# The first chunk's loads, TensorE's loop head and the rounding of w_out, moved

## The chip, the cores and the metric

The kernel runs on one core of one Trainium2 chip. A core has TensorE (matmuls into PSUM), VectorE, ScalarE and GpSimd (elementwise work; GpSimd does not read PSUM), and SyncE, which here issues nearly all DMAs. The engines run their own instruction streams and wait for one another on semaphores. The metric is the device time of one execution in microseconds, lower is better.

## The reference

All in float32, with batch 4, 8 heads, 768 positions, head size 48 (so 3072 tokens of 384):

```python
for t in range(S):                                   # linear attention with a decayed state
    y[:, :, t] = einsum('bhd,bhde->bhe', rt, state + einsum('bhd,bhe->bhde', u[None] * kt, vt))
    state = w[None, :, :, None] * state + einsum('bhd,bhe->bhde', kt, vt)
# soft mixture of 8 experts, 4 slots each
logits = x @ phi                                     # 3072 x 32
slot_input = softmax(logits, over tokens).T @ x
slot_out[e] = relu(slot_input[e] @ w1[e]) @ w2[e]    # 384 -> 1024 -> 384
x = softmax(logits, over slots) @ slot_out
# a dense layer
h = x @ w_in                                         # 384 -> 2048
out = relu(h) ** 2 @ w_out                           # 2048 -> 384
```

## The kernel before

The program is one hand-written stream for each engine. The order on an engine is the order of the code, and every dependence between engines is a semaphore wait (`wait_ge`). TensorE's stream says what happens when:

- **Start** (0 to 13 us). GpSimd makes the identity and masks (`chained`, a semaphore `const_step` counts them), VectorE the powers of the decay, ScalarE clears PSUM and SBUF (`clear`). TensorE runs a warm-up of `WARM` matmuls (L1050), transposes the first two units' keys (L926) and makes the first scores (L934), and then waits for phi, for constants and for cleared tiles before its loop (L1058 to L1060).
- **The loop over chunks** (L1061, 13 to 125 us). The 768 positions are 6 chunks of 128; a chunk has four units, one for each pair of heads (`hp`), over all four batches. A unit on TensorE is: its state (L944, `unit_state`), the next unit's scores (L934), the output (L961 and L966), the transposes of the keys two units on (L926), transposes of x (L952). The first unit of a chunk also makes the slot logits of the chunk before (L991, `slot_logits`), the second gathers x into the slots (L998). TensorE's, VectorE's, ScalarE's and GpSimd's parts of it are `chunk`, `mask_scores`, `second_queries`, `times_keys` and others.
- **SyncE's loads**, one queue, in the order of issue. A unit takes `load_rows` (r and k, 384 KB, into rk, L324) two units ahead, `load_vals` (v, 192 KB, L328) and one half of an expert's first weights (`load_w1`, 768 KB, L332; later `load_w2`). They wait for buffers only: vals for the output four units back (`y_mm`), rows for the queries read from that buffer (`q_done`).
- **The experts** (125 to 154 us): L1110, L1134.
- **The gate** (154 to 180 us): from the experts' output to the last stage. TensorE transposes the mixing weights of 24 tiles in six groups (`turn_mix`, L1121), computes slot_out times w_in (L1155, into wide[2]), ScalarE and VectorE split the product in a rounded part and the rest (gin_hi L639, gin_lo L879), four pairs of matmuls spread it (L1164, L1165) and ScalarE and VectorE copy it out (gin, L644 and L884). w_out is split in the same way, in `PIECES` = 8 pieces: w_hi is the rounded piece, w_lo the rest. Pieces 0 to 3 (`EARLY`) are done by ScalarE (`round_w_out`, L636) and VectorE (`rest_of_w_out`, L875), pieces 4 to 7 by GpSimd (L486, L488).
- **The last stage** (to 397 us): for each of 6 groups of 4 tiles, 16 steps f: `hidden` (h = gin x mix, L1170), relu and square on ScalarE (L662, L665), square and remainder on VectorE (L901, L906), `output` (12 matmuls, L1190). In the first group `output` also waits for w_out's piece f / 2.

## Time and profile before

| | us |
|---|---|
| median of 3 runs | 401.67 |
| lowest, highest | 397.98, 409.40 |
| the profiled execution | 401.77 |
| its span, first to last instruction | 400.06 |
| TensorE busy in it (matmuls) | 372.7 (93%) |
| VectorE, ScalarE, GpSimd busy | 240.3, 201.6, 76.0 |

The profile's second part cuts the span in 40 slices of 10 us; PEclk is the clock that TensorE was granted, in tenths of full speed. The chain that ended last is followed back from the last instruction; "issue" in it is time in which an engine waited for nothing that the profile shows. A timeline has start, length, engine, line, operation, output and inputs, and in brackets the idle time before it with what ended it.

### The profile page before, as it was taken

To read this page: it belongs to the slowest core of one execution; us is meant where nothing else is said; L and a number is where in the kernel's file an instruction comes from. 1 tells how busy PE (TensorE), PEld (TensorE's weight loads), DVE (VectorE), ACT (ScalarE), POOL (GpSimd) and SP (SyncE) were. 2 spreads that over 40 slices of the span, in tenths; PEclk is the share of its full clock that TensorE was granted. 3 is DMA by queue.
4 is the path that set the end of the run, shared out by engine and by line. 5 is a ranking of instruction groups with operands and counts; after the bars stand their busy time and mean duration, and the time that the engine had idled before them with its cause. 6 is when DMAs were issued, how large, how long until landed. Compare 5 with 4: busy or idle time off the path is not lost.

```text
span 400.1 us, 12955 instructions
## 1 busy us (share of the span) xinstructions
PE 372.7 (93%) x5254; PEld 334.4 (84%) x5254; DVE 240.3 (60%) x421; ACT 201.6 (50%) x375; POOL 76.0 (19%) x91
## 2 busy tenths in 40 slices
PE   6776999999998999579999999999999999999997
PEld 5655888888886235369999999999999999999996
DVE  8424567677775811685656666665765575566562
ACT  7322565565643223635556546545645565555552
POOL 7723465454520300930000000000000000000000
PEclk9889899999999999959999999999999999999999
DMA  8959699999954999100002000200100020002002
GB/s 198 314 155 270 192 330 303 300 298 300 301 208 161 389 426 384 60 0 0 2 2 79 0 2 0 79 0 0 59 19 0 0 79 0 0 0 80 0 0 80
DMA packets 17941, 50.72 MB, mean 127 GB/s; under 512 B 2944, under 2 KB 11136, under 8 KB 17536
## 3 DMA queue, kind: packets, MB, share of 16 engines
q1 hardware_dynamic: 17520, 50.44, 38.9%
q8 instruction: 13, 0.21, 0.2%
q10 hardware_dynamic: 400, 0.00, 0.1%
q14 instruction: 8, 0.07, 0.1%
HBM read 45.71 MB, written 4.72 MB: 126 GB/s over the span
## 4 chain that ended last, share of the span: by engine, by line
PE 89%; issue 4%; DVE 3%; DMA 2%; SPq 1%; ACT 0%; DVEq 0%; ACTq 0%
PE out_ps L1190 50%; PE score_ps L934 6%; PE h_ps L1170 5%; PE inc_ps L944 4%; PE y_ps L966 3%; PE turn_ps L926 3%; PE y_ps L961 3%; PE wide L1110 3%; PE wide L1134 3%; PE x_ps L952 2%; PE inc_ps L991 2%; DMA phi_sb<-in_phi 2%; PE inc_ps L998 1%; DVE act_lo L906 1%; DVE acc L784 1%
## 5 line engine op out<-in xcount | busy, mean ns | idle before, releaser
L1190 PE MATMUL out_ps<-w_hi,act_hi 128*128 128x384 f32 x384 | 130.1, 339 | 4.3 <-DVE act_lo L906 4.3
L1190 PE MATMUL out_ps<-w_lo,act_hi 128*128 128x384 f32 x384 | 130.4, 339 | 0.0
L1190 PE MATMUL out_ps<-w_hi,act_lo 128*128 128x384 f32 x384 | 129.6, 337 | 0.0
L901 DVE TENSOR_TENSOR act<-relu_h 128x512 f32<-128x512 f32 x96 | 67.4, 702 | 78.2 <-ACT relu_h L662 78.2
L662 ACT ACTIVATE relu_h<-h_ps 128x512 f32<-128x512 f32 x96 | 57.5, 599 | 98.7 <-PE h_ps L1170 97.6
L1190 PEld LDWEIGHTS out_ps<-w_hi,act_hi 128*128 128x128 f32 x384 | 73.0, 190 | 5.2 <-ACT act_hi L665 3.0
L1190 PEld LDWEIGHTS out_ps<-w_lo,act_hi 128*128 128x128 f32 x384 | 73.0, 190 | 3.9
L1190 PEld LDWEIGHTS out_ps<-w_hi,act_lo 128*128 128x128 f32 x384 | 73.1, 190 | 0.0
L906 DVE TENSOR_TENSOR act_lo<-act,act_hi 128x512 fp32r<-128x512 f32 x96 | 68.4, 712 | 4.6 <-ACT act_hi L665 1.0
L665 ACT ACTIVATE act_hi<-relu_h 128x512 fp32r<-128x512 f32 x96 | 60.8, 633 | 3.8
L1170 PE MATMUL h_ps<-mix_t,gin 128*128 (+1 forms) x96 | 37.8, 396 | 0.4 <-DVE gin L884 0.4
L439 POOL TENSOR_TENSOR queries<-rk,powers 112x512 f32<-112x512 f32 x22 | 26.2, 1189 | 35.8 <-PE y_ps L966 35.8
L934 PE MATMUL score_ps<-queries,keys 64*64 64x128 f32 (+1 forms) x800 | 31.0, 287 | 0.0
L431 POOL TENSOR_TENSOR keys<-rk,powers 112x512 f32<-112x512 f32 x22 | 26.4, 1200 | 15.1 <-DMA rk<-in_rk_t 11.1
L524 ACT ACTIVATE keys_n<-turn_ps 128x448 f32<-128x448 f32 x24 | 13.1, 544 | 31.2 <-PE turn_ps L926 31.0
L934 PEld LDWEIGHTS score_ps<-queries,keys 64*64 64x64 f32 (+1 forms) x800 | 24.9, 142 | 0.2 <-ACT queries L511 0.2
L944 PE MATMUL inc_ps<-vals,keys_n 64*64 64x48 f32 (+1 forms) x768 | 17.1, 224 | 5.8 <-issue 2.4
L764 DVE COPY_PREDICATED scores<-strict,score_ps 128x512 f32<-128x512 uint32 x24 | 17.7, 739 | 7.5 <-PE score_ps L934 7.5
L966 PE MATMUL y_ps<-queries,state_b 48*48 48x64 f32 (+1 forms) x384 | 21.8, 224 | 0.4 <-issue 0.4
L944 PEld LDWEIGHTS inc_ps<-vals,keys_n 64*64 64x64 f32 (+1 forms) x768 | 14.9, 137 | 7.9 <-issue 7.3
L736 DVE COPY x_t<-y_ps 112x256 f32<-112x256 f32 x24 | 10.2, 423 | 18.1 <-PE y_ps L966 18.1
L966 PE MATMUL y_ps<-queries,state_a 64*48 64x64 f32 (+1 forms) x384 | 20.9, 225 | 0.0
(161 smaller groups left out, 438.6 us busy)
## 6 DMA issues: line engine op xcount, KB each, us to landing
w_sb<-in_w SPq DMA_DIRECT2D x16, 768.0 KB, 7.5
rk<-in_rk_t SPq DMA_DIRECT2D x24, 384.0 KB, 7.9
w_room<-in_w SPq DMA_DIRECT2D x8, 768.0 KB, 6.9
vals<-in_rkv_n SPq DMA_DIRECT2D x24, 192.0 KB, 5.6
out_dram<-y_sb SPq DMA_DIRECT2D x5, 768.0 KB, 3.5
w_early<-in_w SPq DMA_DIRECT2D x4, 768.0 KB, 11.0
w_w<-in_w SPq DMA_DIRECT2D x4, 768.0 KB, 7.7
w_in_sb<-in_w_in SPq DMA_DIRECT2D x3, 1024.0 KB, 13.8
```

What stands on the lines that cost most here:

```text
L431: nc.gpsimd.tensor_tensor(keys[hp][0:PAIR], rk[0:PAIR, hp, 1], powers[0:PAIR, 1, hp, 1:P + 1].unsqueeze(1).broadcast_to([PAIR, B, P]), ALU ...
L439: nc.gpsimd.tensor_tensor(queries[0:PAIR, hp // 2, hp % 2], rk[0:PAIR, hp, 0].rearrange("p b (j t) -> p b j t", t=SUB), powers[0:PAIR, 0, ...
L662: nc.scalar.activation(relu_h[f % 2][:, :], h_ps[f % 4][:, :], ACT.Relu).then_inc(relu_done, 1)
L665: nc.scalar.activation(act_hi[f % 4][:, :], relu_h[f % 2][:, :], ACT.Square).then_inc(act_hi_done, 1)
L764: nc.vector.copy_predicated(into, strict[:, :].unsqueeze(1).broadcast_to([P, 2 * B, SUB]), parts[:, :, 0]).then_inc(mask_half, 1)
L901: nc.vector.tensor_tensor(act[f % 2][:, :], relu_h[f % 2][:, :], relu_h[f % 2][:, :], ALU.mult).then_inc(act_done, 1)
L906: nc.vector.tensor_tensor(act_lo[f % 4][:, :], act[f % 2][:, :], act_hi[f % 4][:, :].bitcast(F32), ALU.subtract).then_inc(act_lo_done, 1)
L934: last = nc.tensor.matmul(score_ps[SUBS[j], BANK * h + P * b:BANK * h + P * (b + 1)], keys[hp][KEY_ROWS[h], b, SUBS[j]], queries[KEY_ROWS[ ...
L944: last = nc.tensor.matmul(inc_ps[KEY_ROWS[h], BANK * j + D * b:BANK * j + D * (b + 1)], keys_n[hp % 2][SUBS[j], b, KEY_ROWS[h]], vals[hp][ ...
L966: return nc.tensor.matmul(into_y(j, h ^ (b % 2), b), state, queries[KEY_ROWS[h], hp // 2, hp % 2, b, j], start=False, stop=False, skip_gro ...
L1170: nc.tensor.matmul(h_ps[f % 4][:, :], gin[:, P * f:P * (f + 1)], mix_t[:, bass.ds(g * B, B), :], start=True, stop=True).then_inc(h_mm, 1)
L1190: last = nc.tensor.matmul(out_ps[t][:, 0:DM], a[f % 4][:, tok], w[:, f], start=(f == 0 and i == 0), stop=(f == NF - 1 and i == 2))
```

## The change

At the start, GpSimd and no longer VectorE clears the first 16 rows of rk[0] and rk[1]; VectorE clears x_sb, ones, acc only after the first mask and ScalarE x_t only after the first two units' queries; the warm-up has 8 instead of 14 matmuls. SyncE waits, after six units' rows and four units' vals, for the fourth unit's state (`inc_mm` at 4) before it issues anything more; within a turn vals now go ahead of rows, and w1 comes one expert later in the order. In the gate, `turn_mix` of groups 3 to 5 goes behind the projection, the roundings of pieces 0 to 2 ahead of gin_hi, all eight pieces to ScalarE and VectorE, and the buffers w_hi, w_lo, gin and the PSUM banks of the transposes and of the spread are laid elsewhere. `EARLY` is 3 and counts the pieces that are rounded ahead of gin_hi.

```diff
--- before.py
+++ after.py
...
-EARLY = 4
-W1_FIRST = 2
-WARM = 14
+EARLY = 3
+WARM = 8
...
-    gin = place("gin", [P, FF], F32R, at=w2_early_at)
-
-    w_hi = place("w_hi", [P, NF, DM], F32R, at=room_at)
-    w_lo = place("w_lo", [P, NF, DM], F32R, at=place.end)
-    assert place.end <= late_at
...
+    gin = place("gin", [P, FF], F32R, at=room_at)
+
+
+    w_hi = place("w_hi", [P, NF, DM], F32R, at=w2_early_at)
+    assert place.end <= room_at
+    w_lo = place("w_lo", [P, NF, DM], F32R, at=w_out_at)
...
-        spread = [wide[3][:, 0:BANK], wide[3][:, BANK:2 * BANK], wide[2][:, BANK:2 * BANK], wide[1][:, BANK:2 * BANK]]
+        mix_ps = [wide[3][:, 0:BANK], wide[3][:, BANK:2 * BANK], wide[2][:, BANK:2 * BANK]]
+        spread = [wide[0][:, BANK:2 * BANK], wide[1][:, 0:BANK], wide[1][:, BANK:2 * BANK], wide[2][:, 0:BANK]]
...
             load_rows(0, 0)
             load_rows(0, 1)
+            load_vals(0, 0)
+            load_rows(0, 2)
+            load_vals(0, 1)
+            load_rows(0, 3)
+            sp.wait_ge(cleared, 2)
+            for odd in range(2):
+                for half, rows in enumerate(HEAD_ROWS):
+                    sp.dma_start(phi_sb[odd][rows], phi.rearrange("(a h d) s -> h d a s", h=2, d=D)[half ^ odd]
+                                 ).then_inc(phi_in, 16)
+            load_rows(1, 0)
+            load_vals(0, 2)
+            load_rows(1, 1)
+            load_vals(0, 3)
+            sp.wait_ge(inc_mm, HP)
+            for hp in range(2):
+                load_vals(1, hp)
+                load_rows(1, hp + 2)
+            for half in range(2):
+                load_w1(0, half)
+            for hp in range(2, HP):
+                load_vals(1, hp)
+                load_rows(*later(1, hp, 2))
+                load_w1(1, hp - 2)
+            with sp.Fori(2, CH - 1) as c:
+                for hp in range(HP):
+                    load_vals(c, hp)
+                    load_rows(*later(c, hp, 2))
+                    load_w1(2 * c - 2 + hp // 2, hp % 2)
             for hp in range(HP):
-                load_rows(*later(0, hp, 2))
-                load_vals(0, hp)
-                if hp == 1:
-                    sp.wait_ge(cleared, 2)
-                    for odd in range(2):
-                        for half, rows in enumerate(HEAD_ROWS):
-                            sp.dma_start(phi_sb[odd][rows], phi.rearrange("(a h d) s -> h d a s", h=2, d=D)[half ^ odd]
-                                         ).then_inc(phi_in, 16)
-                if hp >= W1_FIRST:
-                    load_w1(0, hp - W1_FIRST)
-            with sp.Fori(1, CH - 2) as c:
-                for hp in range(HP):
-                    load_rows(*later(c, hp, 2))
-                    load_vals(c, hp)
-                    load_w1(2 * c - 1 + hp // 2, hp % 2)
-            for hp in range(HP):
-                load_rows(*later(CH - 2, hp, 2))
-                load_vals(CH - 2, hp)
-                if hp < W1_FIRST:
-                    load_w1(E - 1, hp)
-                else:
-                    load_w2(0, hp - W1_FIRST)
-            for hp in range(HP):
+                load_vals(CH - 1, hp)
                 if hp + 2 < HP:
                     load_rows(CH - 1, hp + 2)
-                load_vals(CH - 1, hp)
-                if hp < W1_FIRST:
-                    load_w2(1, hp)
+                load_w2(hp // 2, hp % 2)
...
             chained(nc.gpsimd.affine_select(out=ident[:, :], in_=ident[:, :], compare_op=ALU.not_equal, fill=1.0,
                                             base=0, pattern=[[-1, P]], channel_multiplier=1))
+            for hp in range(2):
+                nc.gpsimd.memset(rk[0:GAP, hp], 0.0).then_inc(rk_cleared, 1)
...
-            pool.wait_ge(slot_out_mm, 1)
-            for i in range(EARLY, PIECES):
-                part = slice(NF // PIECES * i, NF // PIECES * (i + 1))
-                pool.wait_ge(w_out_in[i], 16)
-                nc.gpsimd.tensor_copy(w_hi[:, part], w_out_sb[:, part]).then_inc(w_round, 1)
-                pool.wait_ge(w_round, i - EARLY + 1)
-                nc.gpsimd.tensor_tensor(w_lo[:, part], w_out_sb[:, part], w_hi[:, part].bitcast(F32),
-                                        ALU.subtract).then_inc(w_parts, 1)
...
-            clear(x_t[:, :, :, :].rearrange("p a b t -> p (a b t)"), HP * B * P).then_inc(x_cleared, 1)
             copy_keys(0, 0)
             second_queries(0, 0)
             copy_keys(0, 1)
             second_queries(0, 1)
+            clear(x_t[:, :, :, :].rearrange("p a b t -> p (a b t)"), HP * B * P).then_inc(x_cleared, 1)
...
             sc.wait_ge(slot_out_mm, 1)
             for g in range(GROUPS):
                 last = nc.scalar.activation(slot_out[:, g, 0:DM], wide[g][:, 0:DM], ACT.Copy)
             last.then_inc(slot_out_done, 1)
-            keep_mix(range(CH))
+            keep_mix(0)
+            keep_mix(1)
+            round_w_out(0)
+            keep_mix(2)
+            round_w_out(1)
+            round_w_out(2)
+
             sc.wait_ge(zsum_done, 1)
-
-            def round_w_out(i):
-                part = slice(NF // PIECES * i, NF // PIECES * (i + 1))
-                sc.wait_ge(w_out_in[i], 16)
-                nc.scalar.activation(w_hi[:, part], w_out_sb[:, part], ACT.Copy).then_inc(w_hi_done, 1)
-
             sc.wait_ge(gin_mm, 1)
             nc.scalar.activation(gin_hi[:, :], wide[2][:, 0:BANK], ACT.Copy, scale=small[:, 40:41]).then_inc(gin_hi_done, 1)
-            round_w_out(0)
-
-            for q in (0, 2):
-                sc.wait_ge(spread_mm, q + 1)
-                nc.scalar.activation(gin[:, BANK * q:BANK * (q + 1)], spread[q], ACT.Copy).then_inc(gin_even, 1)
+            keep_mix(3)
+            keep_gin(0)
+            keep_mix(5)
...
-                    if first and f < EARLY - 1:
-                        round_w_out(f + 1)
+                    if first and f == 1:
+                        keep_gin(2)
+                    if first and f % 2 and EARLY <= (f + 5) // 2 < PIECES:
+                        round_w_out((f + 5) // 2)
...
+            for i in range(EARLY):
+                rest_of_w_out(i)
             ve.wait_ge(gin_hi_done, 1)
             nc.vector.scalar_tensor_tensor(gin_lo[:, :], wide[2][:, 0:BANK], small[:, 40:41], gin_hi[:, :].bitcast(F32),
                                            ALU.mult, ALU.subtract).then_inc(gin_lo_done, 1)
-            rest_of_w_out(0)
+            ve.wait_ge(mix_mm, 5)
+            nc.vector.tensor_copy(mix_t[:, QUADS * 4:QUADS * 5, :], mix_ps[4 % 3].rearrange("p (t n) -> p t n", n=P)
+                                  ).then_inc(mix_t_odd, 1)
...
+                    pe.wait_ge(state_cleared, 1)
                     output_front(hp)
 
                     if hp == 0:
+                        pe.wait_ge(const_step, SWAP)
+                        pe.wait_ge(phi_in, 4 * 16)
+                        pe.wait_ge(x_cleared, 3)
                         slot_logits(range(HP)).then_inc(lg_mm, 1)
...
-            pe.wait_ge(const_step, SWAP)
-            pe.wait_ge(phi_in, 4 * 16)
-            pe.wait_ge(x_cleared, 4)
-            with pe.Fori(LEAD, LEAD + UNITS, HP) as w:
+            with nc.Fori(LEAD, LEAD + UNITS, HP, engines=[pe.engine], head_slot={pe.engine: 0}) as w:
...
-                    wait(pe, mix_t_done, j - 3)
+                    wait(pe, mix_t_done, j - 2)
                     for t in range(QUADS):
-                        last = nc.tensor.transpose(spread[j % 4][:, P * t:P * (t + 1)],
+                        last = nc.tensor.transpose(mix_ps[j % 3][:, P * t:P * (t + 1)],
...
-            turn_mix(range(2, CH))
+            turn_mix(range(2, 3))
...
+            turn_mix(range(3, CH))
 
             pe.wait_ge(sel_r_done, 1)
             pe.wait_ge(gin_hi_done, 1)
             pe.wait_ge(gin_lo_done, 1)
-            pe.wait_ge(mix_t_done, CH)
...
+                if isinstance(n, int) and n == 3:
+                    pe.wait_ge(gin_even, 2)
...
+            pe.wait_ge(mix_t_done, 1)
             pe.wait_ge(gin_even, 1)
             hidden(0, 0, 0)
             hidden(0, 1, 1)
-            pe.wait_ge(gin_even, 2)
             pe.wait_ge(gin_odd, 2)
+            pe.wait_ge(mix_t_done, CH - 1)
+            pe.wait_ge(mix_t_odd, 1)
...
```

SyncE's loads at the start, before (L317 to L332; rk are rows, vals_63 to vals_66 the four units' values, w_sb the experts' first weights):

```order
L317 DMA w_sb<-in_w_t 96x4
L324 DMA rk<-in_rk_t 96x1024 x3
L328 DMA vals_63<-in_rkv_n 128x384
L324 DMA rk<-in_rk_t 96x1024
L328 DMA vals_64<-in_rkv_n 128x384
L347 DMA phi_sb_83<-in_phi 48x4x32 x2
L347 DMA phi_sb_84<-in_phi 48x4x32 x2
L324 DMA rk<-in_rk_t 96x1024
L328 DMA vals_65<-in_rkv_n 128x384
L332 DMA w_sb<-in_w 128x1536
```

and with the change (the wait for `inc_mm` stands ahead of the second vals_63):

```order
L326 DMA rk<-in_rk_t 96x1024
L330 DMA vals_65<-in_rkv_n 128x384
L326 DMA rk<-in_rk_t 96x1024
L330 DMA vals_66<-in_rkv_n 128x384
L330 DMA vals_63<-in_rkv_n 128x384
L326 DMA rk<-in_rk_t 96x1024
L330 DMA vals_64<-in_rkv_n 128x384
L326 DMA rk<-in_rk_t 96x1024
L334 DMA w_sb<-in_w 128x1536 x2
```

The first weights stood after the third unit's values and now stand after the second chunk's first two units.

ScalarE in the gate, before (hid is the experts' output, wide PSUM):

```order
L628 ACTIVATE hid<-wide 128x384 x2
L623 ACTIVATE mix_t<-wide 128x512 x6
L639 ACTIVATE gin_hi<-wide,small 128x512
L636 ACTIVATE w_hi<-w_out_sb 128x768
L644 ACTIVATE gin<-wide 128x512 x2
L662 ACTIVATE relu_h_109<-h_ps 128x512
```

and with the change:

```order
L635 ACTIVATE hid<-wide 128x384 x2
L621 ACTIVATE mix_t<-wide 128x512 x2
L627 ACTIVATE w_hi<-w_out_sb 128x768
L621 ACTIVATE mix_t<-wide 128x512
L627 ACTIVATE w_hi<-w_out_sb 128x768 x2
L646 ACTIVATE gin_hi<-wide,small 128x512
L621 ACTIVATE mix_t<-wide 128x512
L631 ACTIVATE gin<-wide 128x512
L621 ACTIVATE mix_t<-wide 128x512
L667 ACTIVATE relu_h_109<-h_ps 128x512
```

Three roundings moved ahead of gin_hi, two of the six copies of mix_t behind it, one to VectorE, and the second copy of gin into the last stage.

TensorE in the gate with the change; before, L1132's 16 transposes (there L1121) stood in one piece ahead of the projection (there L1155):

```order
L1132 MATMUL wide<-ident,mix_103 128x128 x8
L1157 MATMUL wide<-pick_105,hid 128x128 x6
L1132 MATMUL wide<-ident,mix_103 128x128 x4
L1166 MATMUL wide<-w_in_sb,out_t 32x512 x12
L1132 MATMUL wide<-ident,mix_103 128x128 x12
L1175 MATMUL wide<-gin_hi,mix_hi 128x512
```

Twelve of the transposes now stand between the projection and the spread matmuls.

## Rows read from the trace of the kernel before

**Rows 1.** The page's second part: granted clock, one digit for 10 us.
```profile
PEclk9889899999999999959999999999999999999999
```
**Rows 2.** The chain that ended last, in order of time: start us, length us, what.
```profile
5.98 6.34 DMA phi_sb<-in_phi
...
19.08 1.30 issue
...
24.09 2.51 issue
...
35.26 3.52 issue
...
388.51 2.09 PE out_ps L1190 x12
390.83 5.74 PE out_ps L1190 x33
```
**Rows 3.** Windows, chunks 2, 3, 4, 0, 1, 5: stretch, length, engines' busy time, clock, DMA, GB/s.
```profile
58.71:75.27 16.56, 15.91 (x595) 14.10 (x595) 11.79 (x26) 9.91 (x26) 9.39 (x9) 1.00 1.03 307
75.27:91.80 16.53, 15.91 (x595) 14.11 (x595) 11.73 (x26) 9.84 (x26) 8.98 (x8) 1.00 1.03 306
91.80:108.32 16.52, 15.90 (x594) 14.10 (x595) 11.73 (x26) 9.87 (x26) 8.48 (x8) 1.00 1.04 289
...
13.01:40.92 27.91, 20.07 (x595) 17.22 (x595) 10.29 (x21) 7.42 (x17) 10.38 (x12) 0.87 0.77 237
40.92:58.71 17.79, 17.16 (x595) 15.36 (x595) 11.90 (x26) 10.09 (x26) 9.45 (x9) 0.93 0.86 263
108.32:124.90 16.58, 16.25 (x618) 14.59 (x618) 11.36 (x25) 7.16 (x19) 2.53 (x2) 1.00 0.46 162
```
**Rows 4.** Timeline of TensorE, the fourth stop in chunk 0.
```profile
31.67 0.21 PE L966 MATMUL y_ps<-queries,state_b 48*48 48x64 f32 x1 [0.45 <-issue]
```
**Rows 5.** Timeline of the start.
```profile
2.52 0.91 DVE L693 MEMSET rk<- 16x1024 f32 x1 [0.16 <-DMA w_sb<-in_w_t]
...
2.98 5.71 PE L1050 MATMUL x_ps<-ident 128*128 128x128 f32 x28 [2.98 <-POOL diag L419]
...
6.59 0.69 DVE L717 TENSOR_TENSOR keys<-rk,powers 112x512 f32<-112x512 f32 x1
...
8.53 0.57 PE L926 MATMUL turn_ps<-ident,keys 112*128 112x112 f32 x4
...
10.35 1.10 PE L934 MATMUL score_ps<-queries,keys 64*64 64x128 f32 x32
...
11.69 0.73 DVE L764 COPY_PREDICATED scores<-strict,score_ps 128x512 f32<-128x512 uint32 x1 [1.09 <-PE score_ps L934]
```
**Rows 6.** DMA queues of the page: TensorE's instruction queue, transfers, MB, share.
```profile
q8 instruction: 13, 0.21, 0.2%
```
**Rows 7.** Timeline of the gate.
```profile
156.87 1.91 PE L1121 MATMUL wide<-ident,mix 128*128 128x128 f32 x16
...
160.66 0.82 POOL L486 CAST w_hi<-w_out_sb 128x768 fp32r<-128x768 f32 x1 [25.62 <-DMA w_out_sb<-in_w_out]
...
162.21 0.83 ACT L636 ACTIVATE w_hi<-w_out_sb 128x768 fp32r<-128x768 f32 x1
...
163.35 0.47 PE L1164 MATMUL wide<-gin_hi,mix_hi 128*128 128x512 f32 x1 [1.86 <-DVE gin_lo L879]
...
168.49 2.60 DVE L875 TENSOR_TENSOR w_lo<-w_out_sb,w_hi 128x768 fp32r<-128x768 f32 x1
...
168.67 0.41 PE L1190 MATMUL out_ps<-w_hi,act_hi 128*128 128x384 f32 x1 [1.91 <-DVE act_lo L906]
...
174.68 0.66 PE L1190 MATMUL out_ps<-w_hi,act_hi 128*128 128x384 f32 x1 [2.43 <-DVE act_lo L906]
...
176.65 0.95 DVE L875 TENSOR_TENSOR w_lo<-w_out_sb,w_hi 128x768 fp32r<-128x768 f32 x1
```
**Rows 8.** Windows: 40 steps of the last stage (columns as in rows 3).
```profile
200.00:292.80 92.80, 92.80 (x522) 91.11 (x521) 57.89 (x87) 51.58 (x86) 0.00 (x0) 1.00 0.07 26
```

47 lines of the change are left out of this document (25 added, 22 removed).

## The prediction

> **What bounds the kernel now.** I read the page's clock and DMA slices first, then the chain that ended last in order of time, then the busy time chunk by chunk, then the timelines of the two places that the diff touches. The chain is TensorE nearly everywhere, so a change is worth what it takes out of TensorE's waits, and there are two places with waits. From 180 us on nothing can be won: one step of the last stage is 12 matmuls in 2.09 us and one hidden matmul, 2.32 us from step to step [rows 2], and 96 such steps are 222.7 us whatever happens before.
>
> The first place is chunk 0. Chunks 2, 3 and 4 take 16.56, 16.53 and 16.52 us, chunk 0 takes 27.91 and chunk 1 17.79 [rows 3]. In chunk 0 TensorE stops four times with nothing to wait for: 1.30, 2.51 and 3.52 us [rows 2] and 0.45 us [rows 4], 7.78 us in all. Between two stops it runs 126 matmuls and 126 weight loads, 252 recorded instructions; one transfer on the instruction queue carries 16 KB [rows 6]; I read the stops as TensorE running off the end of the instructions that are there. They never come back in chunks 1 to 5, so the loop stays resident once it is in. The rest of chunk 0's excess is the clock, which fell to half twice in it after TensorE had idled [rows 1]. Before the chunk, TensorE is held until 12.3 us by the last transfer of phi [rows 2], though it has finished the first scores at 11.4 [rows 5].
>
> The second place is the gate, from the end of the experts (154 us) to 180. The four spread matmuls begin at 163.35, after 1.86 us of waiting; the first output matmul at 168.67, after 1.91; the second step only at 174.68, after 2.43 [rows 7]. The clock is at half for the slice from 170 to 180 [rows 1]. From 168.67 to the end of TensorE at 396.57 [rows 2] are 227.9 us, so 5.2 more than 96 steps need.
>
> **The change, part by part.**
>
> *Start.* VectorE loses two memsets of 0.91 us; the second stood at 2.52, when the decay had already landed [rows 5], so its powers and the first keys come some 0.9 us earlier, at 5.7. GpSimd takes the memsets over, before work that nothing needs before 10 us. The warm-up is 28 recorded matmuls in 5.71 us and ended at 8.69, after the first keys were there at 7.28; with 16 it ends near 6.3. So the key transposes go from 8.53 to about 6.5, the first scores from 10.35 to 8.35 [rows 5], and with no wait for phi the chunk begins right behind them at 9.4 instead of 13.01. What is late next is the mask of the first scores: two copies of 0.73 [rows 5] and their gap on VectorE, 1.6 us from 9.5, so the second scores start near 11.1, where they started near 13.7. Phi has the same transfers ahead of it as now and should land where it does, 12.3, and is asked for first by the slot logits, which come after that. ScalarE's clearing of x_t goes behind the first queries and has until then too. I price it at nothing.
>
> *Instruction stops.* The aligned loop head moves the ends of blocks to 252, 504, 756 and 1008 recorded instructions into a body of 1190 [rows 3]; that is four, as many as the four stops now, so alignment by itself removes none. What can shorten them is the time from entering one block until the next can run. Under load it was 6.2 us (20.38 to 26.60) and 7.1 (31.67 to 38.77); from 26.60 to 31.67, when loads ran for only part of the time, 5.07 [rows 2, 4]. A block's own work is 252/1190 of 16.55, 3.5 us. In the new chunk 0 the queue is full until about 14.5 (3.2 MB of loads) and then empty until TensorE has done the fourth unit's state. So: entry 9.4, next block at 16.0 by the loaded 6.6; then three quiet blocks. Each is bounded by 3.5 us (no stop) and 5.07; I take 4.5, nearer the row, since part of that row ran at half clock. 16.0 + 13.5 + 2.5 us for the last 182 instructions: chunk 1 begins at 32.0, not 40.92, a gain of 8.9. Bounds: no stops at all, 9.4 + 1.2 (mask) + 16.55 = 27.2, gain 13.7; all at 7.1, 40.3, gain 0.6. Chunk 1 loses its half clock: 1.2 more.
> The Trainium skill, "Runtime: NRT & Kernel Launch", section Instruction fetch mechanics, says that TensorE's instructions come in 16 KiB blocks fetched ahead and that crossing a boundary is "mostly hidden". The blocks agree with the trace, the hiding does not: 7.78 us stand open. By the page's rule these stops would be something else, and the sum would keep only the 3.6 us of the earlier entry.
>
> *What the quiet costs.* Chunk 1's loads and the first expert's weights now wait for the fourth unit. A chunk's loads are 4 x (384 + 192 + 768) KB, 5.51 MB; the queue delivered 307, 306 and 289 GB/s in chunks 2 to 4, its engines busy all the time [rows 3], which is 5.08, 5.06 and 4.77 MB. So DMA already falls behind by 1.6 MB (5 us) there; it is covered by the lead that the slow chunk 0 gave it, and chunk 5 asks for little (162 GB/s). The new order spends that lead. From the release on, the four chunks of loads take 4 x 17.9 = 71.7 us and the last rows stand 0.4 before their end; TensorE wants them 3 x 16.55 + 17.5 = 67.2 us after the release. I take the difference, 4 us, as new waiting for rows in chunks 3 to 5. Bounds: 0 (317 GB/s would do it), and 8.7 at 289 GB/s. The rows now stand ahead of the weights of their turn but are issued one unit later; they have most of a chunk's time, so I cost the swap at nothing.
> Loop in sum: 8.9 + 1.2 - 4 = 6.1 us gained.
>
> *Gate.* The transposes of tiles 3 to 5 go behind the gate projection (16 recorded in 1.91 us [rows 7], so 12 are 1.4) and run while ScalarE and VectorE make gin_hi and gin_lo. The projection starts when out_t is there, about 1.05 us earlier, and so does all up to the spread matmuls: 162.25. On ScalarE three roundings of 0.83 [rows 7] come in front of gin_hi. Piece 4 of w_out landed at 160.66 [rows 7] and the pieces (393 KB) land in their order, 1.3 us apart at the 307 GB/s of [rows 3], less if weights alone go faster; piece 2 lies between 158.1 and 160.6, and I take 1 us for a piece, 158.7. ScalarE is then done with it at 159.8, before gin_hi can start at 160.6: 0.8 us of cover; each microsecond that w_out comes later than that is paid in full. The four pieces that GpSimd rounded go to ScalarE and VectorE, one in two steps: their own work is 51.58 and 57.89 us in 40 steps [rows 8], so 2 x 1.29 + 0.83 and 2 x 1.45 + 0.95, 3.4 and 3.9 us of the 4.64 that two steps take, hidden. With GpSimd idle VectorE's subtraction should take the 0.95 us that it took once GpSimd had finished, not 2.60 [rows 7]. First output at 166.7, 1.9 us earlier, and no second stop, 5.2: 7.1 in sum. It rests on the clock staying up: idle stretches here are still 0.4, 0.3 and 1.2 us. If it falls for the 10 us that it did, TensorE, then busy, loses up to 5.
>
> **Sum.** Profiled span 400.06, its own time 401.77, 1.7 more; the median of the three runs, 401.67, is the same. 400.06 - 6.1 - 7.1 + 1.7 = 388.5 us.
>
> **Rivals.**
> 1. *Everything is hidden.* No stops, no late rows: 13.7 + 1.2 + 7.1 off, 379.8 us. For it: the queue is empty for most of the new chunk 0. Against: even the least loaded fetch took 5.07 us against 3.5 of work. Chance 0.18.
> 2. *DMA and clock take it back.* Late rows 8.7, and the clock falls in the gate: 8.9 + 1.2 - 8.7 + 2.1, 398.3 us. For it: the 289 GB/s of chunk 4, and a clock that fell after every longer idle stretch. Chance 0.18.
> 3. *The aligned head costs a fetch.* The loop is entered over padding; if the block of its head is not there, entry pays 5.1 to 7.1 us: 394 to 395.6. Against: the stop at 19.08 [rows 2] stands 336 recorded instructions into the loop, so a boundary lies at 84, and TensorE crossed that one without a stop; two blocks are there at the start, and the head would be in the second. The same section of the Trainium skill says that a taken branch to a block that is not held stalls; no row here shows one. Chance 0.06.
> 4. *Slower: the loop becomes DMA's.* If after the release the queue gave what it gave for rows and values, without weights, some 250 GB/s, a chunk's loads would take 22 us, the last rows would be 20 us late, and the time 405. From 262 GB/s down it is slower than before, from 240 by over 2%. Against: 289 to 307 with the same mix. Chance 0.04.
>
> **Numbers.** The forecast has 0.54, with a range of its own from 384.5 to 393. The range for 8 in 10 goes to 380.5, taking in half of the first rival, and to 397, taking in much of the second and all of the third. About 2%, 8 us, is what a measurement of this kernel tells from no change, as its runs spread. Faster by more than that (under 393.6): 0.51 of the forecast, all of rival 1, a little of 2 and 3, together 0.74; within: 0.22; slower: 0.04.
>
> **What would show it.** Chunk 0 entered near 9.4, and its stops: one of some 2.5 us in the slot logits of the first unit, three of about 1 us; none at half clock. Chunks 3 to 5 longer than 16.55 by some 4 us, GpSimd's keys waiting on rk. First output 12 to 13 us after the experts' last matmul and no second stop. Wrong would be: a stop at the loop head, chunk 1 late from its own rows, or ScalarE held by w_out ahead of gin_hi.

## The result, and the profile after

| | median | lowest to highest | runs |
|---|---|---|---|
| before | 403.18 us | 396.8 to 409.4 | 20 |
| after | 401.36 us | 391.62 to 406.76 | 20 |

The changed kernel takes 0.9885 of the time before, 95% interval 0.9839 to 0.9932: about 4.6 us less, where 13 had been forecast. The ratio compares the quickest runs of each kernel alone (five of the twenty of after, 391.6 to 397.2 us); the medians of all runs lie only 1.8 us apart, and the execution whose profile is read here took 401.88, so a profile of a quicker one (395.62) stands beside it below.

The page's second part of after, the counterpart of [rows 1]: TensorE's granted clock, the DMA engines' busy share, and GB/s, one value for 10 us.
```profile
PEclk9999999999999799999999999999999999999999
DMA  8409999999996979900002000200100020002002
GB/s 204 124 27 310 284 286 278 271 273 270 271 298 271 352 279 429 356 5 2 0 2 79 2 1 2 79 0 0 59 20 0 0 79 0 0 0 79 2 0 79
```
The hold is the 27 in the third place. Behind it the engines' busy share is nine tenths or more in every slice to 120 us, and yet they move only 270 to 286 GB/s in most. (The clock's line has a gap that it does not show: the trace has no clock record before the first grant, and the line reads 9 there. The durations tell more, below.)

Windows of after by chunk, 0 to 4, against [rows 3] (same columns).
```profile
11.39:32.10 20.71, 18.83 (x600) 16.57 (x594) 12.17 (x26) 9.41 (x19) 9.67 (x12) 1.00 0.30 83
32.10:51.06 18.96, 16.10 (x594) 14.10 (x595) 11.74 (x26) 8.79 (x24) 9.34 (x8) 1.00 1.03 296
51.06:70.46 19.40, 16.41 (x595) 14.19 (x595) 11.74 (x26) 9.93 (x27) 9.33 (x8) 1.00 1.03 282
70.46:90.70 20.24, 16.40 (x595) 14.19 (x595) 11.61 (x25) 9.85 (x26) 9.34 (x8) 1.00 1.03 272
90.70:111.17 20.47, 16.39 (x594) 14.18 (x595) 11.61 (x25) 9.94 (x27) 9.34 (x8) 1.00 1.03 268
```
Chunk 1 begins at 32.10 instead of 40.92. Then every chunk takes 2 to 4 us longer than the 16.5 of [rows 3], and its length is near its loads divided by the rate: 5.51 MB at 272 GB/s are 20.3 us.

The chain that ended last in after, long pieces from 36 to 180 us and the end of TensorE; below it GpSimd's waits from 32 to 130 us (engine, line, waited for, us, times, longest), and the page's line on ScalarE's queries (busy us, mean ns, then the idle time before and what ended it).
```profile
36.85 14.07 DMA vals<-in_rkv_n
55.85 14.47 DMA vals<-in_rkv_n
75.82 16.40 DMA rk<-in_rk_t
102.92 12.13 DMA rk<-in_rk_t
136.88 11.02 PE wide L1121 x80
174.94 2.32 PE out_ps L1200 x12
177.49 2.09 PE out_ps L1200 x12
390.93 5.75 PE out_ps L1200 x33
```
```profile
POOL keys L439 <- DMA rk<-in_rk_t: 44.1, 15, 6.9
```
```profile
L510 ACT ACTIVATE queries<-queries,uw 112x512 f32<-112x512 f32 x24 | 17.3, 720 | 44.4 <-POOL queries L447 41.9
```
In the chain of before no DMA stood behind phi [rows 2]; now DMA pieces lie across the whole loop. The values of chunk 2's first unit landed at 50.92 (36.85 and 14.07), and the chunk began at 51.06; those of chunk 3 landed at 70.32, and it began at 70.46. TensorE's own waits name this only in part, because a late row passes through GpSimd (keys and queries) and ScalarE before TensorE feels it:
```profile
PE inc_ps L1008 <- ACT disp L550: 4.0, 4, 1.4
PE inc_ps L954 <- ACT lg_sb L537: 2.7, 3, 1.0
PE inc_ps L954 <- ACT logits L554: 2.1, 3, 1.6
PE inc_ps L954 <- DMA vals<-in_rkv_n: 1.6, 3, 0.7
```
These are TensorE's waits from 32 to 111 us. They put 8.8 us down to ScalarE and 1.6 to DMA; the chain and the lines on GpSimd and ScalarE below it show where ScalarE's lateness comes from.

The gate of after, against [rows 7], in order of time.
```profile
166.23 1.57 ACT L627 ACTIVATE w_hi<-w_out_sb 128x768 fp32r<-128x768 f32 x2
...
168.82 0.69 ACT L646 ACTIVATE gin_hi<-wide,small 128x512 fp32r<-128x512 f32 x1 [1.03 <-PE wide L1166]
...
170.44 0.47 PE L1175 MATMUL wide<-gin_hi,mix_hi 128*128 128x512 f32 x1 [0.29 <-DVE gin_lo L887]
...
174.94 0.41 PE L1200 MATMUL out_ps<-w_hi,act_hi 128*128 128x384 f32 x1 [1.13 <-DVE act_lo L916]
```
The first output matmul is followed by the second step 2.39 us later (177.33), not 6.0; the clock stays up. Before the gate the experts began at 136.88, with 80 matmuls in 11.02 us; in before the same piece of the chain reads:
```profile
130.91 8.77 PE wide L1110 x80
```
So the span of 400.2 us, against 400.06, is made up like this (plus is gained):

| piece | forecast | in the two profiles |
|---|---|---|
| until chunk 1 begins | +8.9 | +8.8 (40.92, 32.10) |
| chunks 1 to 4 | +1.2 - 4 | -11.7 (67.40, 79.07) |
| chunk 5 until the experts | 0 | -3.1 (22.59, 25.71) |
| the experts' first 80 matmuls, in part at half clock | 0 | -2.2 (8.77, 11.02) |
| from there to the end of TensorE | +7.1 | +8.1 |
| sum | +13.2 | -0.1 |

### The profile page after: what moved, and what is told of

The parts are those of the page before. It is cut to its first block, busy times and chain, and to the rows that moved or that the text cites. A ratio compares the mean times of both kernels' runs of the same rounds, so it can differ in the third digit from the quotient of the medians.

```text
span 400.2 us, 12958 instructions
## 1 busy us (share of the span) xinstructions
PE 371.5 (93%) x5242; PEld 330.1 (82%) x5242; DVE 237.9 (59%) x424; ACT 202.9 (51%) x378; POOL 65.3 (16%) x85
## 4 chain that ended last, share of the span: by engine, by line
PE 76%; DMA 15%; issue 4%; DVE 3%; ACT 1%; POOL 1%; SPq 0%; DVEq 0%; ACTq 0%; POOLq 0%
PE out_ps L1200 50%; DMA vals<-in_rkv_n 7%; DMA rk<-in_rk_t 7%; PE h_ps L1183 5%; PE wide L1121 3%; PE score_ps L944 3%; PE wide L1145 3%; PE turn_ps L936 2%; PE y_ps L976 2%; PE inc_ps L1001 1%; PE y_ps L971 1%; PE inc_ps L954 1%; PE x_ps L962 1%; PE wide L1166 1%; POOL queries L447 1%
## 5 line engine op out<-in xcount | busy, mean ns | idle before, releaser
L1200 PE MATMUL out_ps<-w_hi,act_hi 128*128 128x384 f32 x384 | 128.7, 335 | 1.1 <-DVE act_lo L916 1.1
L1200 PE MATMUL out_ps<-w_lo,act_hi 128*128 128x384 f32 x384 | 129.1, 336 | 0.0
L1200 PE MATMUL out_ps<-w_hi,act_lo 128*128 128x384 f32 x384 | 128.3, 334 | 0.0
L911 DVE TENSOR_TENSOR act<-relu_h 128x512 f32<-128x512 f32 x96 | 66.4, 692 | 73.6 <-ACT relu_h L667 73.6
L1200 PEld LDWEIGHTS out_ps<-w_lo,act_hi 128*128 128x128 f32 x384 | 72.0, 188 | 3.9
L916 DVE TENSOR_TENSOR act_lo<-act,act_hi 128x512 fp32r<-128x512 f32 x96 | 66.5, 692 | 4.6 <-ACT act_hi L670 1.0
L510 ACT ACTIVATE queries<-queries,uw 112x512 f32<-112x512 f32 x24 | 17.3, 720 | 44.4 <-POOL queries L447 41.9
L439 POOL TENSOR_TENSOR keys<-rk,powers 112x512 f32<-112x512 f32 x22 | 26.4, 1198 | 53.1 <-DMA rk<-in_rk_t 44.1
L954 PE MATMUL inc_ps<-vals,keys_n 64*48 64x48 f32 (+1 forms) x768 | 16.3, 218 | 10.1 <-ACT lg_sb L537 3.5
L954 PEld LDWEIGHTS inc_ps<-vals,keys_n 64*48 64x48 f32 (+1 forms) x768 | 14.3, 131 | 12.2 <-issue 12.1
L770 DVE COPY_PREDICATED scores<-diag,score_ps 128x512 f32<-128x512 uint32 x24 | 17.8, 742 | 2.9 <-DVE scores L766 0.5
```

The lines of the kernel that those rows point to most:

```text
L439: nc.gpsimd.tensor_tensor(keys[hp][0:PAIR], rk[0:PAIR, hp, 1], powers[0:PAIR, 1, hp, 1:P + 1].unsqueeze(1).broadcast_to([PAIR, B, P]), ALU ...
L911: nc.vector.tensor_tensor(act[f % 2][:, :], relu_h[f % 2][:, :], relu_h[f % 2][:, :], ALU.mult).then_inc(act_done, 1)
L916: nc.vector.tensor_tensor(act_lo[f % 4][:, :], act[f % 2][:, :], act_hi[f % 4][:, :].bitcast(F32), ALU.subtract).then_inc(act_lo_done, 1)
L954: last = nc.tensor.matmul(inc_ps[KEY_ROWS[h], BANK * j + D * b:BANK * j + D * (b + 1)], keys_n[hp % 2][SUBS[j], b, KEY_ROWS[h]], vals[hp][ ...
L1200: last = nc.tensor.matmul(out_ps[t][:, 0:DM], a[f % 4][:, tok], w[:, f], start=(f == 0 and i == 0), stop=(f == NF - 1 and i == 2))
```

## The experiments

Theory A: the hold (SyncE's wait for the fourth unit's state) spends the lead that the loads had, and the queue, slower than forecast, then paces the loop. Theory B: the new order within a turn makes the loads late. Theory C: the shorter warm-up costs clock. "Late" below is the start of chunk 5 less the start of chunk 1 less four chunks of 16.6 us (so it counts stretches at half clock too, as the 1.0 of before, [rows 3]); GB/s is the window from 45 to 85 us of each profile; the ratio is to the kernel before, with its interval.

| kernel | chunk 1 from | chunk 5 from | late | GB/s | ratio |
|---|---|---|---|---|---|
| before | 40.92 | 108.32 | 1.0 | 294 | |
| before, again | 38.76 | 104.91 | -0.2 | 290 | |
| after | 32.10 | 111.17 | 12.7 | 279 | 0.9885 (0.9839 to 0.9932) |
| after, again | 32.43 | 114.42 | 15.6 | 272 | |
| after, third | 29.62 | 105.02 | 9.0 | 290 | |
| 1 no hold | 35.29 | 105.86 | 4.2 | 280 | 0.9864 (0.9794 to 0.9933) |
| 2 old order, no hold | 36.25 | 103.08 | 0.4 | 290 | 0.9735 (0.9647 to 0.9824) |
| 3 gate alone | 42.92 | 109.98 | 0.7 | 288 | 0.9847 (0.9791 to 0.9904) |
| 4 thin weights | 32.03 | 104.84 | 6.4 | 266 | 0.9707 (0.9640 to 0.9773) |
| 5 rows first | 33.97 | 112.00 | 11.6 | 276 | 0.9866 (0.9811 to 0.9921) |
| 6 plain head | 32.45 | 108.35 | 9.5 | 285 | none; 393.4 to 404.7 us |
| 7 warm-up of 14 | 30.23 | 110.52 | 13.9 | 283 | 1.0025 (0.9975 to 1.0076) |
| 8 hold for two units | 37.19 | 106.87 | 3.3 | 277 | 0.9896 (0.9821 to 0.9970) |
| 9 old order, hold | 32.90 | 118.82 | 19.5 | 266 | 1.0165 (1.0071 to 1.0260) |
| 9 again | 33.88 | 114.16 | 13.9 | 280 | 401.21 us, one run |
| 10 thin weights, no hold | 32.83 | 102.39 | 3.2 | 256 | 0.9719 (0.9617 to 0.9822) |
| 11 late weights | 32.36 | 98.78 | 0.0 | 288 | 0.9791 (0.9684 to 0.9898) |
| 11 again | 31.80 | 98.96 | 0.8 | 275 | 0.9781 (0.9701 to 0.9861) |

**1. No hold.**
```diff
-            sp.wait_ge(inc_mm, HP)
```

> The changed kernel without the one line by which SyncE waits for the fourth unit's state before it issues chunk 1's loads. Theory A (the quiet spends the lead that the loads had, and the loop is then paced by the queue): the instruction stops of chunk 0 come back, chunk 1 begins at 36 to 40 us instead of 32.1, but chunks 2 to 4 take 16.5 to 17 us again instead of 19.4 to 20.5, chunk 5 begins at 103 to 107 instead of 111.2; the kernel ends 4 to 8 us earlier than the changed one. Theory B (the new order within a turn, values before rows and rows one unit later, is what makes the loads late): chunks 2 to 4 stay at 19 us or more although nothing was held, and the kernel is as slow as the changed one or slower. Theory C (TensorE's clock, since the warm-up is shorter, eats the gain): the chunks from 2 on do not move, and the first chunk runs at half clock with its stops.

Windows of chunks 2, 3 and 4:
```profile
51.90:68.50 16.60, 15.97 (x595) 14.11 (x595) 11.76 (x26) 9.87 (x26) 8.05 (x7) 1.00 1.02 270
68.50:85.14 16.64, 15.97 (x595) 14.10 (x595) 11.80 (x26) 9.51 (x25) 6.97 (x6) 1.00 1.03 275
85.14:105.86 20.72, 16.41 (x595) 14.21 (x595) 11.79 (x26) 9.61 (x26) 9.36 (x8) 1.00 1.03 271
```
At 270 to 275 GB/s, no more than in after, chunks 1 to 3 run at TensorE's own pace, until the lead is used up in chunk 4. The stops are back (1.51, 3.25 and 0.38 us in the chain). A's mechanism holds, though not for chunk 4 (A wanted 17 us at most) and not in the time (A wanted 4 to 8 us less than after); B, which wanted 19 us a chunk here too, does not hold, and C does not. By the ratio the time is that of after: what the hold wins at the front it loses in the loop.

**2. Old order, no hold; 3. the gate alone.** Kernel 2 is the change with before's list of loads (its chunk 0 against after is shown); kernel 3 is before with the gate's part of the diff only (against before).
```diff
+            for hp in range(HP):
+                load_rows(*later(0, hp, 2))
+                load_vals(0, hp)
...
+                if hp >= W1_FIRST:
+                    load_w1(0, hp - W1_FIRST)
```
```diff
-EARLY = 4
+EARLY = 3
...
-                nc.gpsimd.tensor_copy(w_hi[:, part], w_out_sb[:, part]).then_inc(w_round, 1)
...
-            turn_mix(range(2, CH))
+            turn_mix(range(2, 3))
...
+            turn_mix(range(3, CH))
```

> The changed kernel with the whole order of SyncE's loads as it was before: no quiet, rows before values, the first expert's weights in chunk 0. The start, the loop head and the gate stay as changed. Theory A: like the kernel that only lacks the quiet, within 2 us; chunks 2 to 4 at 16.5 to 17 us, chunk 5 begins at 103 to 107. Theory B: chunks 2 to 4 at 16.5 only here, and this kernel is 5 us or more faster than the one that only lacks the quiet. Theory C: no faster than the changed kernel.

> The kernel before with the gate's part of the change alone (GpSimd out of it, transposes of tiles 3 to 5 behind the projection, new places for gin and the two roundings). All theories: the loop as before, chunk 5 begins near 108.3; from the experts' last matmul to the first output matmul 12 to 13 us instead of 14.5, no second stop, the gate worth 5 to 8 us, ratio to before 0.980 to 0.988. If the clock falls in the gate as it did before, only 2 to 4 us, ratio 0.99 to 0.995.

Kernel 2 keeps its lead to the end (late by 0.4 us) and is faster than after by more than the intervals: the start and the gate together are worth 2.65%, some 10.7 us, and the new loads with the hold take 1.5% back. It is also 4.6 us faster than kernel 1 by the medians (390.88 and 395.48), where A had wanted 2 us at most and B 5 or more: a miss for A, which kernel 5 takes up. By the profiles kernel 1 is 3.8 us later, and 2.7 of them are the lower rate (22.04 MB at 280 GB/s against 290). The gate alone is worth 1.53%, 6.2 us, close to the 7.1 forecast.

**4. Thin weights.** Three half experts a chunk instead of four, hold kept; the core of the edit:
```diff
-                    load_w1(2 * c - 2 + hp // 2, hp % 2)
+                    weights(1 if hp < HP - 1 else 0)
```

> The changed kernel with the quiet kept and the experts' first weights spread thinner: three half experts a chunk in chunks 1 to 4 instead of four, the last four in chunk 5, where two experts' second weights stood, and those issued behind the loop. A chunk of the loop then asks for 4.72 MB instead of 5.51. Theory A: at the 268 to 296 GB/s of the changed kernel's loop that is 16.0 to 17.6 us, at TensorE's own pace of 16.5, so chunks 1 to 4 take 16.5 to 17.6 us, chunk 5 begins at 99 to 103 instead of 111.2, GpSimd's wait for rows falls from 44 us to under 15, and the kernel ends 5 to 10 us earlier than the changed one. Theory B: chunks stay at 18.5 us or more, since order and latency do not change. Theory C: no change in the loop.

The time is as theory A had it, the pace only in part: the queue moved 266 GB/s in this execution, chunk 2 still took 21.15 us, a part of it at half clock, and chunk 5 began at 104.84, where A had wanted 99 to 103. Two windows of this profile show why GB/s alone misleads: the loop, and the stretch in which weights go almost alone.
```profile
45.00:85.00 40.00, 35.77 (x1291) 31.70 (x1294) 24.68 (x54) 20.34 (x52) 19.57 (x17) 0.96 1.03 266
110.00:145.00 35.00, 33.15 (x641) 18.37 (x633) 19.87 (x43) 11.10 (x22) 5.53 (x16) 1.00 1.02 416
```

**5. Rows first.** The hold kept, rows ahead of values in each turn.
```diff
-                    load_vals(c, hp)
                     load_rows(*later(c, hp, 2))
+                    load_vals(c, hp)
```

> The changed kernel, quiet kept, with rows issued ahead of values in each turn, as before the change. The loop's loads moved at 267 to 277 GB/s in the three kernels with values first and at 286 to 301 in the three with rows first. Theory A1 (only the spent lead counts; the rate differs from execution to execution): 265 to 285 GB/s here too, chunks 1 to 4 at 19 to 20.5 us, time as the changed kernel within 1%. Theory B1 (the order sets the rate): 286 to 301 GB/s, so 18.3 to 19.3 us for a chunk's 5.51 MB, chunk 5 begins at 105 to 109 us instead of 111.2, 3 to 5 us faster than the changed kernel.

276 GB/s, chunk 5 at 112.0, time as after: with the hold, the order within a turn sets neither rate nor time. Theory B falls.

**6. Plain head; 7. warm-up of 14.**
```diff
-            with nc.Fori(LEAD, LEAD + UNITS, HP, engines=[pe.engine], head_slot={pe.engine: 0}) as w:
+            with pe.Fori(LEAD, LEAD + UNITS, HP) as w:
```
```diff
-WARM = 8
+WARM = 14
```

> The changed kernel with TensorE's loop at whatever slot of an instruction block it falls, as before. If the aligned head matters: chunk 0 has one or more stops of 1 us or more again and chunk 1 begins at 34 us or later. If only the quiet removes the stops: chunk 0 as changed, chunk 1 begins at 31.5 to 32.5 us, time as the changed kernel within 0.5%. If the aligned head itself costs a fetch: chunk 0 is entered or passed 1 us or more faster here.

> The changed kernel with the warm-up loop of before, 14 rounds. Theory C: the clock comes at about 6 us as before instead of 18.7 us, the key transposes wait for the warm-up until 8.7 us and chunk 0 is entered near 10.5 to 11 us, its first half runs at full clock, and chunk 1 begins at 28 to 30 us instead of 32.1; the release comes as much earlier, so the kernel gains 2 to 4 us. Theory A: the same gain in chunk 0, and the loop behind it is still paced by the queue, 19 to 20.5 us a chunk. If the clock falls again within chunk 0, chunk 1 begins at 31.5 to 33 us and nothing is gained.

Without the aligned head chunk 1 begins at 32.45, with one stop of 1.61 us in chunk 0 (until 25.36 us); kernels with the aligned head showed one of 1.5 to 2.1 us until about 16 us in most of their profiles. No worth of the head can be seen in this one profile. The longer warm-up brought chunk 1 to 30.23, and chunk 5 no earlier than 110.52: TensorE came sooner to the same queue. Theory C falls. By the ratio kernel 7 is even slower than after; the runs do not show why.

**8. Hold for two units.**
```diff
-            sp.wait_ge(inc_mm, HP)
+            sp.wait_ge(inc_mm, 2)
```

> The changed kernel with a shorter hold: SyncE waits for the second unit's state instead of the fourth, so the loads come some 7 us earlier. Theory A: the queue's backlog is 7 us shorter, chunk 5 begins at 103.5 to 107 instead of 111.2, less one or two stops in chunk 0 (chunk 1 begins at 32.5 to 35); 4 to 7 us faster than the changed kernel. If the stops of chunk 0 grow by as much as the release comes earlier: no faster. If the rate alone counts and not the lead: no faster.

Chunk 5 begins at 106.87, inside theory A's bounds, but chunk 1 at 37.19, outside: a stop of 3.53 us came back, and chunk 0 took 27.29 us. The ratio is that of after. Between a hold of four units, of two and none (kernels after, 8 and 1) front and loop trade about one for one.

**9. Old order with the hold**, profiled twice; the edit against kernel 2.
```diff
+            sp.wait_ge(inc_mm, HP)
             with sp.Fori(1, CH - 2) as c:
```

> The kernel with the old order of loads (start and gate as changed) plus one line: SyncE waits for the fourth unit's state ahead of chunk 1's loads. Unlike in the changed kernel, the first expert's weights, 1.57 MB, are loaded before the hold. Theory A: the hold costs what it costs in the changed kernel less the 1.57 MB, 5 to 6 us at 280 to 290 GB/s: chunk 1 begins at 32 to 34 us, chunks 2 to 4 at 17.5 to 19.5 us, chunk 5 at 104 to 107 instead of 103.1 without the hold; 1 to 4 us slower than without it, 2 to 5 us faster than the changed kernel. Theory B2 (what lowers the rate from 290 to 280 GB/s between 45 and 85 us is which expert's weights go with which chunk, or the later issue of rows, not the hold): 288 to 294 GB/s there; if the hold lowers it: 276 to 285.

> The old order with the hold, profiled a second time; its four runs were 405 to 409 us and its one profile showed 267 GB/s. If the low rate is this program's own: 262 to 271 GB/s and 404 us or more again. If it was that execution: 275 GB/s or more and under 402 us.

This missed: 19.5 and 13.9 us late, the slowest kernel of all, though 1.57 MB were loaded ahead of the hold. That step of the expectation was wrong: the old list has the same four half experts a chunk behind the release (in chunk 4 two of them are second weights), so as many bytes stand ahead of the last rows as in after. What was loaded before the hold shortens nothing that is queued behind it. The second profile, 280 GB/s against 266, puts the lowest rate down to that execution. Why the kernel is slower than after too, by 2.8% in the ratios, is not shown.

**10. Thin weights, no hold; 11. late weights, hold kept.** Kernel 10 is kernel 4 without the line of the hold. Kernel 11 has one, three, three, four and five half experts in chunks 1 to 5; against kernel 4:
```diff
-            weights(1)
...
                 load_rows(*later(1, hp, 2))
-                weights(1)
+            weights(1)
...
-                    weights(1 if hp < HP - 1 else 0)
+                    weights(1 if hp < HP - 1 or c == CH - 2 else 0)
...
-                weights(1)
+                weights(1 if hp < HP - 1 else 2)
```

> The kernel with thinner weights (three half experts a chunk) without the hold: the fourth corner of hold or no hold against four or three halves. Theory A: with thin weights the queue has room either way, so the hold shows its own worth here: without it chunk 1 begins at 35 to 37 us instead of 32.0, but no chunk after it is late by more than 0.5 us (the one with the hold lost 4.6 us in chunk 2 and 1.4 in chunk 4), so chunk 5 begins at 102 to 104.8 and the two kernels are within 0.7% of each other; and this one is 3 to 7 us faster than the one with four halves and no hold, whose chunk 4 was late by 4.1 us. Theory B: thin weights help by a lighter mix, the hold costs nothing: the kernel with the hold is 3 us faster than this one.

> The changed kernel, hold kept, with the weights moved further back: one half expert after chunk 1's loads, three in chunks 2 and 3, four in chunk 4, five in chunk 5, the second weights of two experts behind the loop. Theory A: after the release the queue has 3.1 MB for chunk 1, 11 us, so it makes its lead again within chunk 1; no chunk is late, chunks 1 to 4 take 16.5 to 16.9 us, chunk 5 begins at 98 to 99.5, the experts at 120 to 122 if their weights are there (23.6 MB after the release at 275 GB/s: 114 us). The gate is then held by w_out, which the queue delivers behind all else; the kernel is 2 to 5 us faster than the one with three halves a chunk, 384 to 388 us. If the weights are late, the experts wait and it is no faster than that one.

> The kernel with the hold and the weights moved back (one, three, three, four and five half experts a chunk), timed in more rounds: its first four runs spread from 385.6 to 396.1 us. Theory A: 386 to 391 us median, ratio to before 0.965 to 0.978, faster than the changed kernel (0.9885) by 1% or more and not slower than the one with three halves a chunk. If its slower executions are ones with a lower rate, a profile of 390 us or more shows chunks over 17 us or the experts or the gate waiting for weights; if they are the clock's, stretches at half clock behind the loop.

Kernel 10 takes the time of kernel 4, as A had it, but in two points A missed: chunk 1 began at 32.83 and not at 35 to 37, so with thin weights even loads that were not held brought back a stop of only 1.46 us, and chunks 3 and 4 were late (3.2 us in all, 256 GB/s). Windows of kernel 11, chunks 1 to 4 and then up to the experts:
```profile
32.36:49.01 16.65, 15.97 (x595) 14.11 (x595) 11.72 (x26) 10.17 (x26) 11.51 (x10) 1.00 1.03 288
49.01:65.60 16.59, 15.97 (x594) 14.10 (x595) 11.76 (x26) 9.84 (x26) 9.38 (x8) 1.00 1.03 283
65.60:82.19 16.59, 15.97 (x594) 14.10 (x595) 11.79 (x26) 9.88 (x26) 9.31 (x8) 1.00 1.03 290
82.19:98.78 16.59, 15.97 (x594) 14.10 (x595) 11.78 (x26) 9.87 (x26) 9.37 (x8) 1.00 1.04 302
98.78:121.47 22.69, 20.96 (x660) 17.62 (x660) 14.24 (x36) 8.73 (x25) 2.80 (x3) 0.99 1.02 404
```
No chunk of the loop is late in it, with the whole hold in place: this is theory A's own test, and its mechanism holds. The time falls short: the profiled execution took 385.61 us, but the medians were 391.07 and 391.42, where A had forecast 384 to 388, and the kernel is not faster than kernel 4. The second profile, of an execution with 275 GB/s and a span of 389.0 us, shows the next bounds, in the window from chunk 5 to the experts and in the chain:
```profile
98.96:124.93 25.97, 21.88 (x660) 18.09 (x660) 13.93 (x35) 8.76 (x26) 5.16 (x5) 0.96 1.02 376
```
```profile
124.93 11.18 PE wide L1127 x80
...
139.03 15.50 DMA w_out_sb<-in_w_out
```
Late rows are back in chunk 5 (GpSimd's keys waited 3.2 us for them), and it took 25.97 us to the experts instead of 22.69. The weights moved back also hold up w_out, and the gate waits for it; that is the smaller part, 23.2 us from the end of the 80 matmuls to the first spread matmul (159.31) against 22.5 in the first profile. Kernels 2, 4, 10 and 11 all end near 391 us; kernel 4 beats before and after alike, its interval lying below that of after. Which of the four is best the runs do not tell.

**The rate.** Before and after were profiled again, unchanged.

> The kernel before, unchanged, profiled a second time: how far the queue's rate in chunks 2 to 4 moves from execution to execution. If the rate is the program's own: 298 to 303 GB/s again from 60 to 105 us. If it differs from one execution to the next: anything down to 270.

> The changed kernel, unchanged, profiled a second time. If the queue's rate in the loop is the program's own: 277 to 282 GB/s from 45 to 85 us and 19 to 20.5 us a chunk again. If it differs from execution to execution: anything from 265 to 300 GB/s, and the execution's time goes with it, about 0.28 us for each GB/s (22 MB of loads after the release).

> The same once more: a third sample of rate and time of the changed kernel, with the same two readings.

Before again, chunks 1 to 4; then after again, chunks 2 and 3; then after for the third time, chunks 2 and 3.
```profile
38.76:55.29 16.53, 15.90 (x594) 14.10 (x595) 11.66 (x26) 9.87 (x26) 9.30 (x9) 1.00 0.94 281
55.29:71.82 16.53, 15.91 (x595) 14.10 (x595) 11.77 (x26) 9.88 (x26) 9.07 (x8) 1.00 1.03 288
71.82:88.38 16.56, 15.91 (x595) 14.10 (x595) 11.77 (x26) 9.91 (x26) 8.42 (x8) 1.00 1.03 282
88.38:104.91 16.53, 15.91 (x595) 14.11 (x595) 11.78 (x26) 9.84 (x26) 9.00 (x8) 1.00 1.03 320
```
```profile
51.74:72.00 20.26, 16.39 (x594) 14.19 (x595) 11.62 (x25) 9.88 (x26) 9.35 (x8) 1.00 1.03 269
72.00:92.50 20.50, 16.39 (x595) 14.20 (x595) 11.62 (x25) 9.84 (x26) 9.36 (x8) 1.00 1.03 267
```
```profile
48.26:67.10 18.84, 16.39 (x594) 14.19 (x595) 11.55 (x26) 9.80 (x26) 9.32 (x8) 1.00 1.03 291
67.10:86.01 18.91, 16.39 (x594) 14.19 (x595) 11.63 (x26) 9.87 (x26) 9.34 (x8) 1.00 1.03 289
```
One program, three executions, 272, 279 and 290 GB/s from 45 to 85 us, and times of 404.96, 401.88 and 395.62 us in that order. Before too moved 281 to 288 in chunks 1 to 3 of its second profile, and did not feel it, since it had its lead. So the rate differs from execution to execution. Whether the kernels with the new list of loads are also lower on the whole is open: the six programs of these with four half experts a chunk (after, 1, 5, 6, 7, 8) show 272 to 290, the three that load as before without a hold 288 to 294, but kernel 9, before's list with the hold, 266 and 280. What else ran on the chip at the time is not on record.

## Why the prediction was wrong

**The failed step** is "What the quiet costs": "I take the difference, 4 us". The mechanism was right: four chunks of 5.51 MB at the queue's rate, less the 67.2 us until TensorE wants the last rows. The size was not: in the three profiles of after chunk 5 starts 9.0 to 15.6 us late, because the rate in the term was too high. In the profile of after the four chunks' loads took 82.0 us, from the first issue at 28.16 to the last landing at 110.20, where 71.7 had been forecast; in the other two profiles of after they took 84.9 and 77.8. By the term's own sum the rates from 45 to 85 us give 13.4 us late at 272 GB/s, 11.4 at 279 and 8.4 at 290; measured were 15.6, 12.7 and 9.0. That these come so near is in part luck: the sum leaves 0.4 us between the last rows and the end of the loads, but half an expert stands there (786 KB, 2.6 us at 307 GB/s), by which the forecast would have been some 2 us. With both put right, 82.0 less 2.7 (the last rows landed at 107.52) less 67.2, the sum gives 12.1. The bound of no waiting at 317 GB/s goes with that order; by 0.4 us it would be 326.

The forecast took 307 GB/s, the highest row of [rows 3], from one execution, and set its bound at the third, 289, as if three chunks of one profile were the spread. What the bound of 8.7 us called the worst case is the best of the three profiles. The rival "DMA and clock take it back", 398.3 us with 0.18, had the mechanism and nearly the size; the fall of the clock came in the experts, not in the gate. Nor is there room for a larger lead: even in before SyncE waited 65.7 us for buffers of values (20 waits from 12 to 125 us), so the queue never runs more than about a chunk's loads ahead.

**Behind the loop.** Chunk 5, costed at nothing, took 3.1 us more up to the experts, as its rows were late too. The experts' first 80 matmuls took 11.02 us against 8.77, TensorE's granted clock being 0.79 in them after it had worked for 5.49 of the 6.88 us before. The change is hardly the cause of that: before took 10.46 us there in its second profile, and kernels that were not late 10.17 and 10.46 (kernels 11 and 2).

**Start.** Chunk 1 was forecast for 32.0 and began at 32.10, but by luck, two errors that cancelled: chunk 0 was entered at 11.39 instead of 9.4, at half clock, and had 0.7 us of stops instead of some 5.5. In the third profile of after the full clock came at about 6 us; chunk 0 was entered at 9.90 and left at 29.62. Timeline of the first scores, in the first and in the third profile of after, and of the first stop in the third:
```profile
9.62 1.99 PE L944 MATMUL score_ps<-queries,keys 64*64 64x128 f32 x32
```
```profile
8.83 1.10 PE L944 MATMUL score_ps<-queries,keys 64*64 64x128 f32 x32
...
15.72 0.85 PE L1001 MATMUL inc_ps<-x_t,phi_sb 112*32 112x128 f32 x20 [1.50 <-issue]
```
The same 32 matmuls take 1.99 us at half clock and 1.10 at full. The stop is the forecast one, its block usable at 15.72 for a forecast 16.0; at half clock TensorE came to that block later and did not stop. After it the quiet fetches cost 0.3 us in all in that profile, nearer to the bound of no stops than to the 4.5 us a block that was taken; so far the first rival was right. That loads in flight make the stops is shown by the kernels without the whole hold: behind the first block they lost 3.6, 2.9, 4.2 and 1.8 us to stops (kernels 1, 2, 8 and 10), those with it and the aligned head 1.0 at most. By the Trainium skill, "Runtime: NRT & Kernel Launch", section Instruction fetch mechanics, crossing a block is mostly hidden: the traces agree for an idle queue and not for a busy one.

**Gate.** Forecast 7.1, 8.1 in the two profiles, 6.2 us by kernel 3 alone. First output 12.3 us after the experts' last matmul, no second stop, the clock up, ScalarE not held by w_out ahead of gin_hi: as forecast.

**Rivals.** The aligned head cost nothing that can be seen (kernel 6), and bought nothing either. The loop did become DMA's, as in the rival on the slower side, but at 268 to 296 GB/s, above the 262 from which it would have decided (by the prediction's own sum 260, and 237 and not 240 for 2%).

## What to carry to other kernels

A queue that is busy all the time without anybody waiting has a lead, and the lead is a quantity of bytes: before a change spends it, work out what the loop asks and what the queue gives, with the lowest rate of several executions, not the best row of one. What counts is how many bytes stand ahead of the next needed load when the queue is let go; loads that are needed late (here weights) belong behind the ones that are needed soon. And when an engine's waits name another engine, follow the chain of waits down to the transfer before believing the name.

## What the runs showed of the hardware

- The rate of one mix of loads, with the DMA engines busy throughout, was 267 to 291 GB/s in chunks 2 and 3 of three executions of one program; weights almost alone went at 416 (kernel 4). With three half experts a chunk the rate from 45 to 85 us was 256 and 266 in kernels 10 and 4 but 288 and 275 in kernel 11, so fewer weights in the mix do not explain a low rate. What makes an execution slow was not found.
- The first grant of the full clock came at about 6, 8 and 18.6 us in three executions of after, with the same warm-up in front. What decides it the runs do not show.
- A late row shows under another engine's name: GpSimd waited 44.1 us for rows in after, ScalarE 41.9 for GpSimd's queries, and so 8.8 us of TensorE's waits from 32 to 111 us bear ScalarE's name and 1.6 that of DMA.
